# A two-stage dense product computed transposed, with its gate in four 32-column groups

### Which function is being tuned?

```python
# attention, 4 batches x 8 heads x 576 rows x 64, gives x: 2304 x 512
h = x @ w_in                 # 512 -> 2048
x = (h * np.cos(h)) @ w_out  # 2048 -> 512
logits = x @ w_gate          # 512 -> 8 experts
# pairs (token, expert) are taken in falling order of their logit, until
# each token has one expert and each expert has its 288 tokens
for e in range(8):
    out[mask[e]] = np.maximum(x[mask[e]] @ w1[e], 0.0) @ w2[e]
```

### What does the change do?

`project` now makes the output transposed: w_out is the stationary operand, the hidden slice the moving one, 12 matmuls of 384 columns in four banks instead of 9 of 512 in three. ScalarE copies the four banks to a new buffer `xT`. For the gate, each 128-row chunk of the gate's weights, padded from 8 to 32 columns, multiplies the 384 tokens of its chunk into its own 32 partitions of one bank; VectorE copies the bank, and a small matmul with `fold` (four identities on top of each other) sums the four parts and turns them back, tokens on partitions. The rows for `x_rows` are made by transposing `xT`, for the last tile in the expert stage. VectorE builds `wide` and `fold` once at the start of the dense stage. `xT` shares its memory with buffers of the other two stages.

```diff
-        xs = [sb(f"xs{i}", [P, DM], f32) for i in range(SUB)]
-        xt = [plain[:, 0:DM], plain[:, DM:2 * DM], sb("xt2", [P, DM], f32)[:]]
-        ps_x = [pb(f"x{i}", [P, DM]) for i in range(SUB)]
+        xs = [plain[:, 0:DM], plain[:, DM:2 * DM], sb("xs2", [P, DM], f32)[:]]
+        wide = plain[:, 2 * DM:2 * DM + DC * QUAD].rearrange("p (c n) -> p c n", c=DC)
+        fold = sb("fold", [P, E], f32)
+        parts = sb("parts", [P, TT], f32)
+        ps_x = [pb(f"x{i}", [P, DM]) for i in range(DC)]
...
+                for d in range(DC):
+                    if f == 0 and d < SUB:
+                        pe.wait_ge(s_xs, SUB * t + d - SUB + 1 + SEED)
+                    if f == 0 and d == DC - 1:
+                        pe.wait_ge(s_logc, t + SEED)
+                    w = slice(f * DM + d * P, f * DM + (d + 1) * P)
+                    out = ps_x[d][:, 0:TT]
+                    nc.tensor.matmul(out, wh[1][:, w], gh[f % GR][:], start=f == 0, stop=False)
+                    nc.tensor.matmul(out, wh[1][:, w], gl[f % GR][:], start=False, stop=False)
+                    last = nc.tensor.matmul(out, wl[1][:, w], gh[f % GR][:], start=False, stop=f == FC - 1)
+                    if f == FC - 1 and d < DC - 1:
+                        last.then_inc(s_done, 1)
+                last.then_inc(s_out, 1)
+
+            def rows_transposed(t):
+                pe.wait_ge(s_xTc, DC * (t + 1))
                 for m in range(SUB):
-                    if f == 0:
-                        pe.wait_ge(s_logc, SUB * t + SEED)
-                    g = slice(m * P, (m + 1) * P)
-                    w = slice(f * DM, (f + 1) * DM)
-                    nc.tensor.matmul(ps_x[m][:], gh[f % GR][:, g], wh[1][:, w], start=f == 0, stop=False)
-                    nc.tensor.matmul(ps_x[m][:], gl[f % GR][:, g], wh[1][:, w], start=False, stop=False)
-                    last = nc.tensor.matmul(ps_x[m][:], gh[f % GR][:, g], wl[1][:, w], start=False, stop=f == FC - 1)
-                last.then_inc(s_out, 1)
-
-            def rows_transposed(t):
+                    for c in range(DC):
+                        last = nc.tensor.transpose(ps_x[m][:, c * P:(c + 1) * P], xT[:, c, m * P:(m + 1) * P], identf[:])
+                    last.then_inc(s_rows, 1)
+
+            def gate_chunk(c):
+                last = nc.tensor.matmul(ps_x[DC - 1][QUAD * c:QUAD * (c + 1), 0:TT], wide[:, c, :], xT[:, c, :],
+                                        start=True, stop=True)
+                if c == DC - 1:
+                    last.then_inc(s_gated, 1)
+
+            def gate(t):
+                if isinstance(t, int) and t == 0:
+                    pe.wait_ge(s_wide, N_WIDE)
+                for c in range(DC):
+                    gate_chunk(c)
+
+            def fold_logits(m):
+                last = nc.tensor.matmul(ps_x[DC - 1][:, m * E:(m + 1) * E], parts[:, m * P:(m + 1) * P], fold[:],
+                                        start=True, stop=True)
+                if m == SUB - 1:
+                    last.then_inc(s_log, 1)
+
+            def folded(t, m):
+                if m == SUB - 1:
+                    pe.wait_ge(s_parts, t + 1)
+                    for part in range(SUB):
+                        fold_logits(part)
+
+            def last_logits(t):
+
+                for c in range(DC):
+                    pe.wait_ge(s_xTc, DC * t + c + 1)
+                    last = nc.tensor.matmul(ps_h[0][QUAD * c:QUAD * (c + 1), 0:TT], wide[:, c, :], xT[:, c, :],
+                                            start=True, stop=True)
+                last.then_inc(s_gated, 1)
                 for m in range(SUB):
-                    pe.wait_ge(s_xs, SUB * t + m + 1)
-                    for c in range(DC):
-                        last = nc.tensor.transpose(ps_x[m][:, c * P:(c + 1) * P], xs[m][:, c * P:(c + 1) * P], identf[:])
-                    last.then_inc(s_xT, 1)
-
-            def gate_logits(t, m):
-                pe.wait_ge(s_xTc, SUB * t + m + 1)
-                for c in range(DC):
-                    last = nc.tensor.matmul(ps_x[m][:, 0:E], xt[m][:, c * P:(c + 1) * P], wg[:, c, :],
-                                            start=c == 0, stop=c == DC - 1)
-                last.then_inc(s_log, 1)
+                    pe.wait_ge(s_parts, t + m + 1)
+                    fold_logits(m)
...
-                    rows_transposed(t)
-                    if not end:
+                        rows_transposed(t)
+                        gate(t)
                         hidden(i + s, 1 - s, 2, t * FC + FC + 2)
-                    if end:
-                        for m in range(SUB):
-                            gate_logits(t, m)
-                    else:
-                        hidden(i + s, 1 - s, 3, t * FC + FC + 3, between=lambda m: gate_logits(t, m))
+                        hidden(i + s, 1 - s, 3, t * FC + FC + 3, between=lambda m: folded(t, m))
...
-            def copy_transposed(t):
+            def copy_rows(t):
                 for m in range(SUB):
-                    dve.wait_ge(s_xT, SUB * t + m + 1)
-                    nc.vector.tensor_copy(xt[m], ps_x[m][:]).then_inc(s_xTc, 1)
+                    dve.wait_ge(s_rows, SUB * t + m + 1)
+                    dve.wait_ge(s_xout, 16 * SUB * t + DMA_SEED)
+                    nc.vector.tensor_copy(xs[m], ps_x[m][:]).then_inc(s_xs, 1)
+
+            def copy_parts(t):
+                dve.wait_ge(s_gated, t + 1)
+                nc.vector.tensor_copy(parts[:], ps_x[DC - 1][:, 0:TT]).then_inc(s_parts, 1)
 
             def copy_logits(t):
+                dve.wait_ge(s_log, t + 1)
+                nc.vector.tensor_copy(logits[:, bass.ds(t * SUB, SUB), :].rearrange("p a e -> p (a e)"),
+                                      ps_x[DC - 1][:, 0:SUB * E]).then_inc(s_logc, 1)
+
+            def last_parts():
+                dve.wait_ge(s_gated, TILES)
                 for m in range(SUB):
-                    dve.wait_ge(s_log, SUB * t + m + 1)
-                    nc.vector.tensor_copy(logits[:, bass.ds(t * SUB + m, 1), :].rearrange("p a e -> p (a e)"),
-                                          ps_x[m][:, 0:E]).then_inc(s_logc, 1)
+                    cols = slice(m * P, (m + 1) * P)
+                    nc.vector.tensor_copy(parts[:, cols], ps_h[0][:, cols]).then_inc(s_parts, 1)
...
-                         meanwhile={FC - 3: lambda: copy_transposed(t),
-                                    FC - 2: lambda: copy_logits(t)}.get(f, lambda: None),
+                         meanwhile={FC - 3: lambda: (copy_rows(t), copy_parts(t)),
+                                    FC - 1: lambda: copy_logits(t)}.get(f, lambda: None),
...
+            dve.wait_ge(s_wg, 16)
+            dve.wait_ge(s_x0out[1], 8 * PAIRS * B + DMA_SEED)
+            nc.vector.memset(wide, 0.0).then_inc(s_wide, 1)
+            nc.vector.tensor_tensor(fold[:], identf[:, 0:E], identf[:, QUAD:QUAD + E], ALU.add).then_inc(s_wide, 1)
+            dve.wait_ge(s_wide, 2)
+            nc.vector.tensor_copy(wide[:, :, 0:E], wg[:]).then_inc(s_wide, 1)
+            for first in (2 * QUAD, 3 * QUAD):
+                nc.vector.tensor_tensor(fold[:], fold[:], identf[:, first:first + E], ALU.add).then_inc(s_wide, 1)
+                dve.wait_ge(s_wide, 2 + first // QUAD)
...
-            def rows(t):
-                act.wait_ge(s_out, FC * (t + 1))
-                for m in range(SUB):
-                    act.wait_ge(s_xout, 16 * SUB * t + DMA_SEED)
-                    nc.scalar.activation(xs[m][:], ps_x[m][:], ACT.Copy).then_inc(s_xs, 1)
+            def transposed(t):
+                act.wait_ge(s_log, t)
+                for d in range(DC):
+                    if d < DC - 1:
+                        act.wait_ge(s_done, (DC - 1) * t + d + 1)
+                    else:
+                        act.wait_ge(s_out, FC * (t + 1))
+                    nc.scalar.activation(xT[:, d, :], ps_x[d][:, 0:TT], ACT.Copy).then_inc(s_xTc, 1)
...
+            for m in range(SUB):
+                sp.wait_ge(s_lastrows, m + 1)
+                sp.dma_start(x_d[(TILES - 1) * TT + m * P:(TILES - 1) * TT + (m + 1) * P, :], last_rows[m])\
+                    .then_inc(s_lastout, 16)
...
+            for m in range(SUB):
+                for c in range(DC):
+                    last = nc.tensor.transpose(ps_y[m][:, c * P:(c + 1) * P], xT[:, c, m * P:(m + 1) * P], identf[:])
+                last.then_inc(s_back, 1)
...
+            for m in range(SUB):
+                act.wait_ge(s_back, m + 1)
+                nc.scalar.activation(last_rows[m], ps_y[m][:], ACT.Copy).then_inc(s_lastrows, 1)
```

More of the change, by code:

```diff
@@ L92, in build @@
         wg = sb("wg", [P, DC, E], f32)
+        xT = sb("xT", [P, DC, TT], f32)
         s_first, s_tile = sem("first"), [sem(f"tile{i}") for i in range(2)]
@@ L117, in build @@
         s_const, s_tab = sem("const"), sem("tables")
```

(74 more changed lines are left out.)

### What did one profiled run look like?

The page is one execution under the profiler, slowest core; times in us unless marked ns, Lnnn a source line. Parts: engine busy times, 40 slices in busy tenths (PEclk is TensorE's granted clock), DMA queues, the critical chain, the costliest instruction groups (busy, mean ns, idle before and its releaser), DMA issues. The chain is left out here.

```text
span 852.8 us, 16295 instructions
## 1 busy us (share of the span) xinstructions
PE 783.4 (92%) x5900; PEld 709.7 (83%) x5900; DVE 587.0 (69%) x1488; ACT 454.0 (53%) x1057; POOL 209.8 (25%) x258
## 2 busy tenths in 40 slices
PE   6888889999999999999999999625999999999995
PEld 4666678989989999988998999524999999989995
DVE  4999949768786785776878667577886786763211
ACT  4999957555555654545555555103264363363451
POOL 5652202422341151341234111001111211211211
PEclk9999979999999999999999999856999999999999
DMA  5897723555565546656555452128697897987960
GB/s 212 276 299 242 237 85 125 197 204 190 199 195 213 185 174 223 222 171 232 188 199 201 169 178 105 62 91 324 235 339 260 303 329 248 326 307 245 349 226 28
DMA packets 73864, 183.21 MB, mean 215 GB/s; under 512 B 7056, under 2 KB 26000, under 8 KB 73792
## 3 DMA queue, kind: packets, MB, share of 16 engines
q1 hardware_dynamic: 49648, 96.19, 32.1%
q0 software_dynamic: 24000, 85.73, 29.7%
q10 hardware_dynamic: 144, 0.31, 0.1%
HBM read 134.50 MB, written 47.71 MB: 214 GB/s over the span
## 5 line engine op out<-in xcount | busy, mean ns | idle before, releaser
L803 ACT ACTIVATE d_angle<-d_angle 128x384 f32<-128x384 f32 x96 | 50.4, 525 | 154.9 <-DVE d_angle L731 154.9
L667 PE MATMUL d_x<-k_w_hi,d_gh 128*128 128x512 f32 x288 | 114.5, 397 | 0.3 <-DVE d_gl L741 0.3
L669 PE MATMUL d_x<-k_w_lo,d_gh 128*128 128x512 f32 x288 | 114.3, 397 | 0.0
L668 PE MATMUL d_x<-k_w_hi,d_gl 128*128 128x512 f32 x288 | 113.6, 395 | 0.0
L727 DVE TENSOR_SCALAR d_turns<-d_h 128x384 int32<-128x384 f32 x96 | 53.2, 555 | 70.5 <-PE d_h L650 70.5
L603 POOL DMA_DIRECT2D w_low<-k_raw x64 | 36.5, 571 | 265.1 <-DVE k_raw L771 265.1
L741 DVE TENSOR_TENSOR d_gl<-d_angle,d_gh 128x384 fp32r<-128x384 f32 x96 | 68.5, 714 | 31.6 <-ACT d_gh L812 28.2
L1431 ACT ACTIVATE k_w_hi<-k_raw 128x1024 fp32r<-128x1024 f32 x64 | 67.4, 1053 | 34.1 <-DMA k_raw<-in_w 34.1
L650 PE MATMUL d_h<-k_xh,k_w_hi 128*128 128x384 f32 x384 | 83.8, 340 | 1.7 <-PEq L139 1.7
L650 PE MATMUL d_h<-k_xh,k_w_lo 128*128 128x384 f32 x384 | 83.4, 339 | 0.0
L650 PE MATMUL d_h<-k_xl,k_w_hi 128*128 128x384 f32 x384 | 83.3, 339 | 0.0
(11 more groups left out here) (196 smaller groups left out, 1724.5 us busy)
## 6 DMA issues: line engine op xcount, KB each, us to landing
k_raw<-in_w POOLq DMA_DIRECT2D x64, 512.0 KB, 5.0
w_low<-k_raw POOLq DMA_DIRECT2D x64, 512.0 KB, 3.0
k_raw<-in_w SPq DMA_DIRECT2D x64, 512.0 KB, 6.4
k_w_lo<-w_low SPq DMA_DIRECT2D x64, 512.0 KB, 7.7
a_v<-in_vW SPq DMA_DIRECT2D x16, 384.0 KB, 6.7
a_q<-in_qT SPq DMA_DIRECT2D x16, 288.0 KB, 3.4
x<-k_plain SPq DMA_DIRECT2D x16, 288.0 KB, 6.0
x_rows<-d_xs SPq DMA_DIRECT2D x18, 256.0 KB, 2.1
```

The lines of the kernel that those rows point to most:

```text
L667: nc.tensor.matmul(ps_x[m][:], gh[f % GR][:, g], wh[1][:, w], start=f == 0, stop=False)
L668: nc.tensor.matmul(ps_x[m][:], gl[f % GR][:, g], wh[1][:, w], start=False, stop=False)
L669: last = nc.tensor.matmul(ps_x[m][:], gh[f % GR][:, g], wl[1][:, w], start=False, stop=f == FC - 1)
```

### What were the times without the change?

| | |
|---|---|
| profiled execution | 854.69 us |
| its span | 852.8 us |
| TensorE (PE) busy | 783.4 us, 92% |
| VectorE (DVE) busy | 587.0 us, 69% |
| ScalarE (ACT) busy | 454.0 us, 53% |
| granted TensorE clock, mean | 0.968 |
| PE busy from 200 to 280 us (dense stage) | 80.00 of 80.00 us |
| DVE busy there | 59.66 us |
| PE busy from 520 to 600 us (end of dense, first routing) | 48.20 of 80.00 us |
| PE waits on the gate's and the row copies' data, 160 to 640 us | 0.7 us in one wait |

### What happened to the run time?

The edit saved 0.58% of the run time.

The changed kernel takes 851.29 us, the median of five runs (848.68 to 851.53), against 855.48 us for the kernel before, measured again in five runs. The ratio is 0.9942 with a 95% interval of 0.9925 to 0.9958: 3.6 to 6.4 us faster, 4.2 us by the medians. The profiled execution before has a span of 852.8 us and the one after 849.5, so the two traces show 3.3 us of it.

The account below looks back on a forecast made before the run. TensorE was taken to bind the dense stage, with VectorE busy about three quarters of the time. Projection -1.5, end of the stage -2.5, tables +0.3 and boundaries near zero gave about -3.7 us, or 853.3 us, range 847 to 859.5.

Parts of the forecast that it names:

- end of the dense stage: From the last projection matmul to the last logits, 5.4 us before and about 2.9 after: -2.5 us.
- projection: 12 matmuls of 384 columns take 2.09 us against 2.11 for 9 of 512: -1.5 us over 96 slices.
- the five tile boundaries: Between tiles, the wait for VectorE's copy of the logits mostly gives back the gate's saving: near zero.
- start of the stage: Building the tables on VectorE at the start of the dense stage adds 0.3 us.
- The gate: On TensorE, 0.7 to 1.6 us plus 0.7 for the fold, against 2.9: saves 0.6 to 1.4 a tile.
- The rival: VectorE runs 1.5 us later at each boundary than counted and TensorE stalls there: 861 us; chance of slower 0.12.

Follow-up runs that it names:

- the one with both edits: The changed kernel with the logits' copy one hidden slice earlier and the gate's matmuls in one column group: 856.34 us, ratio 1.0015 to the kernel before.

### Why was the prediction right in its total, and wrong at the tile boundaries?

The forecast was 853.3 us, 3.7 us less than the 857.02 us it started from; measured were 4.2 us less (851.29 against 855.48), inside the range of 847 to 859.5. The chances, 0.42 for faster by over half a per cent and 0.46 for within it, fit a result of 0.58%. But its terms were off and cancelled in part, so that the total came this close is partly luck. The two traces are 3.3 us apart, and this is made up of: end of the dense stage −2.4, projection −2.3, the five tile boundaries +2.6, start of the stage +0.2, clock in the first routing round −0.4, expert stage −1.0. The forecast had −2.5, −1.5, zero, +0.3 and nothing for the last two.

**The main cause.** The routing of tokens to experts starts only when the last tile's logits are there, and the change makes them come sooner. From the last projection matmul to the last logits' copy 5.40 us passed before and 3.00 after; that is 2.4 us, and the forecast had 2.5. Most of it comes from transposing, copying and storing the last tile's rows during routing. With only this undone, 4.62 us passed to the last logits, so the move is worth 1.6 of the 2.4 us; for the other 0.8 (the cheaper gate, the copies that start ahead of the last matmul) no run tells the parts apart. Routing then began 6.16 us after the last projection matmul instead of 3.52 (5.90 before the change), because the end of the stage also had to wait for the store to land, and the kernel took 853.33 us instead of 851.29: half the gain was gone. The second part is the projection, next.

**The projection: right in sign, too small.** The forecast took 2.09 for 2.11 us a slice and wrote 1.5 us for 96 slices; its own 0.02 us would give 1.9. Between boundaries, a tile takes 58.23 us after and 58.64 before (period less boundary: 71.10 − 12.87, 70.98 − 12.34), 0.027 us for each of its 15 slices. Between the first projection matmul and the last, boundaries left out, the 90 such slices bring 2.3 us. The term was mis-sized by this product, and because it rested on one rounded pair of slices (2.09 and 2.11, where the 15-slice mean gives a difference of 0.027). Only the traces show this; no run changed the projection alone.

**The gate: right on TensorE.** The forecast gave 0.7 to 1.6 us for the four column groups and 0.7 for the fold. The trace has 0.79 and 0.58. For the gate before, the forecast had 2.9 us a tile, 24 records of 0.12; from start to next start they took 2.43. So gate and fold save 1.06 us a tile, within the forecast's 0.6 to 1.4, and without the wait TensorE would have reached the fourth bank at about 199.56 us (the matmul before it starts at 199.39), a little ahead of the forecast's 199.7 to 200.5. That the groups overlap was shown by putting all four into one group: their eight records then took 2.69 us instead of 0.79, and the kernel 858.18 us instead of 851.29, slower than before the change. The Trainium skill, page "TensorE: Matmul & The Clock Gate", section "Part 3: Packing small matmuls — row/col tiling", says that matmuls in different column groups run concurrently and gives 2.38 times for three groups of 32 at 512 columns. The traces agree that they overlap: four groups at 384 columns gave 2.69 / 0.79 = 3.4 times here.

**The boundaries: the step that failed.** The forecast said that VectorE's copy of the logits would hold back the projection's fourth bank until 201.0 us, and that the five boundaries would "come out near zero". The copy came when it said: it started at 200.79 and the matmul behind it at 201.02, after 1.29 us of idle time. But a boundary came out 0.53 us longer than before (12.87 against 12.34), 2.6 us in all; by the forecast's own figures, 201.0 against 200.9, it would have been 0.1 each. Three small things add up to the 0.53. The stretch starts 0.21 us earlier than before the change, but TensorE doesn't go on earlier with it: VectorE, which starts its work of this boundary at 191.07 us, needs 9.72 us from there to the start of the copy, where 9.7 were counted, and TensorE goes on 0.23 us behind that, which was not counted. TensorE resumes at 201.02 us, where before it was three quarters through that projection at 200.83: 0.19 us. And the first matmul after the wait takes 0.29 us to the next one's start instead of 0.17: 0.12 us. With the copy moved ahead by one hidden slice and nothing else changed, the wait was gone, the boundary took 11.29 us, and the kernel 842.61 us. So the gate's saving was real, 1.05 us a boundary (the twelve transposes take 0.17 us longer, the hidden slices between them 0.15 less), and this one placement cost 8.7 us of the median. That was the largest number in the whole change, and the forecast, which saw the wait, did not ask what its removal would be worth.

**The rival.** The forecast's way to slower was that VectorE would run 1.5 us later at each boundary than counted, 861 us. It ran as counted up to the copy (9.72 us against 9.7), and the matmul behind the copy started 0.23 us after it.

**Not in the forecast.** The first routing round ran at the full granted clock after 3.30 us of idle time (0.72 us for 18 matmuls), and at half of it after 5.32 us before (1.12 us): 0.4 us. It did not always follow the change: one variant of the changed kernel, with the same 3.30 us of idle time, also took 1.12 us. And the trace before contains a wait of 0.70 us for a gather that the trace after lacks; it turned up as 1.09 us at another expert in the kernel with the gate in one group and the early copy, and in none of the other four traces, so I take it for scatter between executions, not for an effect of the change. Building `wide` and `fold` was counted with 0.3 us and cost nothing that shows: the first projection came 0.17 us later, and the dense stage's first matmul had already started 0.27 us later (117.47 against 117.20).

### What carries over to other kernels?

When a change makes work cheaper on the busy engine, look at where in the other engines' order the results of that work are picked up: a ready result waited 3.6 us for a 0.17 us copy, and moving that copy by one step was worth twice the whole change. Work that is not needed for the next decision (here the stored rows) belongs behind it, in a stage where its engines idle. A hidden cost shows only when the wait in front of it is gone: against a gate in one column group, the side-by-side gate was worth 6.9 us with the wait in place and 13.7 us without it (12.3 of them by the trace).

### What did the runs show of the hardware that was not expected?

- Eight records of f32 matmuls with 32 stationary and 384 moving columns, in four column groups one after another in program order, take 0.79 us from start to next start; in one group 2.69. Each single record is as long in both (0.498 and 0.489 us on average).
- A projection of 12 matmuls of 384 columns takes 2.080 us and one of 9 of 512 columns 2.107, for the same 4608 columns: the longer moving operand is not the cheaper one here.
- The granted clock at the first routing round is not settled by the idle time ahead of it: after 3.30 us of idle time and the same twelve transposes, 18 matmuls took 0.72, 0.73 and 0.73 us in three kernels (the changed one, the one with the early copy, the one with the gate in one group) and 1.12 us in a fourth (the one with both edits). After 5.32 and 6.37 us they took 1.12 us each. It is worth 0.4 us, and why the fourth differs stays open.
